# Routing rows to experts through a list of row numbers instead of through sorted rows

### What is the reference?

```python
def reference(...):
    x = attention(r, k, v, w, u)              # 4 batches x 8 heads x 768 steps of a decaying state, head size 48
    x = moe(x, w_in, w_out, g_ln)             # 3072 x 384: x @ w_in, SoLU, layer norm, @ w_out
    logits = x @ w_gate                       # 3072 tokens, 8 experts
    expert_idx = np.argmax(logits, axis=1)
    probs = np.exp(logits - logits.max(-1, keepdims=True))
    probs /= probs.sum(-1, keepdims=True) + 1e-09
    gate_w = probs[np.arange(N), expert_idx]
    for e in range(E):
        mask = expert_idx == e
        xe = x[mask]
        ye = np.maximum(xe @ w1[e], 0.0) @ w2[e]
        out[mask] = gate_w[mask, None] * ye
```

### What does the change do?

`xs` goes. The rows of a chunk are stored by SP, unsorted, in a buffer `x2r` (in the order in which the kernel makes them). What GpSimd scatters is one number a token, its row in `x2r`, into a list `order` that is laid out as `xs` was and is filled with numbers of pad rows at the start. The eight pad tiles go. After the table, ACT reads the list for each of the 33 tiles (128 numbers, one a partition) into a column of `PICK`, and GpSimd gathers the tile's rows from `x2r` by that column, with an indirect DMA.

```diff
+        NOROW = HE[:, 3 * P:3 * P + ROWS // P].bitcast(i32)
...
-        def pad_rows(eng, experts):
-            eng.wait_ge(s["padpos_ready"], 1)
-            for e in experts:
-                row = eng.value_load(PADPOS[0:1, e:e + 1], min_val=0, max_val=E * CAP - P)
-                eng.dma_start(xs[bass.ds(row, P), :], PADROW).then_inc(s["pads_out"], 16)
...
 # SP, start
+            sp.wait_ge(s["consts_f"], 1)
+            sp.dma_start(order.rearrange("(p k) o -> p (k o)", p=P), NOROW).then_inc(s["order_filled"], 16)
+            def rows_store(c):
+                sp.wait_ge(s["id_ready"], 2 * c + 2)
+                sp.wait_ge(s["gate_ready"], c + 1)
+                sp.dma_start(x2r[2 * P * c:2 * P * (c + 1), :].rearrange("(i p) x -> p i x", p=P),
+                             XO[c % 2][:, :, 0:XW]).then_inc(rows_out[c % 2], 16)
...
 # SP, in the loop over chunks, behind the loads of the chunk after
+                if g >= 2:
+                    rows_store(g - 2)
...
 # SP, end of the first stage
-            sp.dma_start(xs[E * CAP:ROWS, :], PADROW).then_inc(s["pad_tile_out"], 16)
+            sp.dma_start(x2r[N:N + P, :], PADROW).then_inc(s["pad_tile_out"], 16)
             sp.wait_ge(s["w2_split"], 1)
             sp.wait_ge(s["c0_ready"], NG)
             sp.wait_ge(s["kv_done"], NG)
+            rows_store(NG - 1)
             weights(1)
-            pad_rows(sp, range(E // 2))
...
 # GpSimd, scatter(c)
                     nc.gpsimd.indirect_dma_start(
-                        out=xs[:, :], out_offset=bass.IndirectOffsetOnAxis(ap=POS[c % 2][:, i:i + 1], axis=0),
-                        in_=XO[c % 2][:, i, 0:XW], in_offset=None).then_inc(scattered[c % 2], 16)
+                        out=order[:, :], out_offset=bass.IndirectOffsetOnAxis(ap=POS[c % 2][:, i:i + 1], axis=0),
+                        in_=WHERE[:, 2 * c + i:2 * c + i + 1], in_offset=None).then_inc(scattered[c % 2], 16)
...
 # GpSimd, second stage
-            pool.wait_ge(s["pads_out"], 16 * E)
...
             def load(j, q):
-                row = pool.value_load(TAB[0:1, 0, bass.ds(j, 1)], min_val=0, max_val=E * CAP)
-                pool.dma_start(XS[q][:, :], xs[bass.ds(row, P), :]).then_inc(xs_in[q], 16)
+                if isinstance(j, int):
+                    pool.wait_ge(s["picked_first"], 16 * 4) if j < 4 else pool.wait_ge(s["picked"], 16 * (JX - 4))
+                nc.gpsimd.tensor_copy(ROW[q][:, :], PICK[:, bass.ds(j, 1)]).then_inc(s["row_ready"], 1)
+                pool.wait_ge(s["row_ready"], j + 1)
+                fence(pool)
+                nc.gpsimd.indirect_dma_start(
+                    out=XS[q][:, :], out_offset=None, in_=x2r[:, :],
+                    in_offset=bass.IndirectOffsetOnAxis(ap=ROW[q][:, :], axis=0)).then_inc(xs_in[q], 16)
...
 # ACT, x2_copy(m)
-                    act.wait_ge(scattered[c % 2], 32 * (c // 2))
+                    act.wait_ge(rows_out[c % 2], 16 * (c // 2))
...
 # ACT, between the stages, ahead of rows_high(0, 0)
-            pad_rows(act, range(E // 2, E))
+            for p in range(2):
+                act.wait_ge(scattered[p], 32 * len(range(p, NG, 2)))
+            act.wait_ge(s["table_ready"], 1)
+            for j in range(JX):
+                row = act.value_load(TAB[0:1, 0, j:j + 1], min_val=0, max_val=E * CAP)
+                act.dma_start(PICK[:, j:j + 1], order[bass.ds(row, P), :]).then_inc(s["picked_first" if j < 4 else "picked"], 16)
```

More of the change, by code:

```diff
@@ L42, in build @@
     AX = mybir.AxisListType.X
-    xs = nc.dram_tensor("xs", [ROWS, XW], f32).ap()
+    x2r = nc.dram_tensor("x2r", [N + P, XW], f32).ap()
+    order = nc.dram_tensor("order", [ROWS, 1], i32).ap()
     ctx = ExitStack()
@@ L104, in build @@
         CNT, NTL, END, ROWC, SLOTW = (sb(n, [P, E]) for n in ("CNT", "NTL", "END", "ROWC", "SLOTW"))
-        PADPOS = sb("PADPOS", [P, E], i32)
+        WHERE = sb("WHERE", [P, NT], i32)
+        PICK = sb("PICK", [P, JX], i32)
+        ROW = [sb(f"ROW{q}", [P, 1], i32) for q in range(4)]
+        NOROW = HE[:, 3 * P:3 * P + ROWS // P].bitcast(i32)
         K128 = sb("K128", [P, NT])
@@ L138, in build @@
                  "rank_done", "rank_copied", "counted", "pj_ready", "pair_counted", "pos_summed", "pos_ready", "id_ready",
-                 "cnt_done", "padrow_ready", "pad_tile_out", "padpos_ready", "pads_out", "tab_step", "table_ready",
+                 "cnt_done", "padrow_ready", "pad_tile_out", "order_filled", "picked_first", "picked", "row_ready", "tab_step", "table_ready",
                  "raw_in", "first_low", "w_part_done", "w1_split", "w2_split",
@@ L146, in build @@
         scattered = [sem(f"scattered{p}") for p in range(2)]
+        rows_out = [sem(f"rows_out{p}") for p in range(2)]
         xs_in = [sem(f"xs_in{q}") for q in range(4)]
@@ L344, in scatter @@
                     nc.gpsimd.tensor_copy(XO[c % 2][:, i, DM + 1:XW].bitcast(i32), IDS[:, m:m + 1]).then_inc(s["id_ready"], 1)
-                pool.wait_ge(s["id_ready"], 2 * c + 2)
-                pool.wait_ge(s["gate_ready"], c + 1)
+                if c == 0:
+                    pool.wait_ge(s["order_filled"], 16)
                 pool.wait_ge(s["pos_ready"], c + 1)
@@ L374, in _ @@
             nc.gpsimd.iota(IDS[:, :], pattern=[[C, NG], [2 * S, 2]], base=0, channel_multiplier=1)
+            nc.gpsimd.iota(WHERE[:, :], pattern=[[P, NT]], base=0, channel_multiplier=1)
+            nc.gpsimd.iota(NOROW, pattern=[[0, ROWS // P]], base=N, channel_multiplier=1)
             nc.gpsimd.iota(HALF_ID, pattern=[[0, NT]], base=S - C, channel_multiplier=0).then_inc(s["consts"], 1)
@@ L412, in _ @@
             pool.wait_ge(s["pad_tile_out"], 16)
-            pool.wait_ge(s["pads_out"], 16 * E)
             for p in range(2):
-                pool.wait_ge(scattered[p], 32 * len(range(p, NT // 2, 2)))
-            pool.wait_ge(s["table_ready"], 1)
+                pool.wait_ge(rows_out[p], 16 * len(range(p, NG, 2)))
             def load(j, q):
-                row = pool.value_load(TAB[0:1, 0, bass.ds(j, 1)], min_val=0, max_val=E * CAP)
-                pool.dma_start(XS[q][:, :], xs[bass.ds(row, P), :]).then_inc(xs_in[q], 16)
+                if isinstance(j, int):
[6 more added lines that the diff above has]
+                    in_offset=bass.IndirectOffsetOnAxis(ap=ROW[q][:, :], axis=0)).then_inc(xs_in[q], 16)
             def store(j, q):
@@ L564, in solu @@
                     dve.wait_ge(s["lnt_done"], 2 * m)
+                else:
+                    dve.wait_ge(s["order_filled"], 16)
                 if m >= 2:
@@ L698, in _ @@
             link(nc.vector.tensor_copy(cnt[:, :], PM[0][:, 0:E]))
-            nc.vector.tensor_tensor(PADPOS[:, :], cnt[:, :], ECAP[:, :], ALU.add).then_inc(s["padpos_ready"], 1)
             link(nc.vector.tensor_tensor(CMP, cnt[:, :].unsqueeze(2).to_broadcast([P, E, NT]),
@@ L783, in wct_copy @@
                 if k == 0:
-                    act.wait_ge(s["consts_f"], 1)
+                    act.wait_ge(s["order_filled"], 16)
                 if k == 2:
```

### What does the profiler show before the change?

How to read it: one execution, slowest core, us unless ns; L and a number is a source line. 1 busy time by engine, 2 the same in 40 slices (tenths; PEclk the granted TensorE clock), 3 DMA queues, 4 the chain that set the end, 5 groups by cost and what they waited for, 6 DMA issues and landing times.

```text
span 873.7 us, 24998 instructions
## 1 busy us (share of the span) xinstructions
PE 736.6 (84%) x10051; PEld 650.3 (74%) x10052; DVE 462.9 (53%) x836; ACT 300.0 (34%) x574; POOL 353.1 (40%) x367
## 2 busy tenths in 40 slices
PE   0587788988888898898989960799899999999994
PEld 0466677877777787787878850698789988899894
DVE  2663668687786868687686546036434624510000
ACT  4113133323232333423234430244344444444441
POOL 6622123231333313533334221256455656554552
PEclk9996899999999999999899995799999999999998
DMA  9514050532507054153500027333334434211100
GB/s 258 115 22 89 3 111 11 120 69 62 130 2 189 31 111 76 55 102 102 129 21 2 21 78 237 129 110 108 105 110 138 144 117 141 72 43 43 36 24 10
DMA packets 28984, 75.92 MB, mean 87 GB/s; under 512 B 3738, under 2 KB 14277, under 8 KB 27744
## 3 DMA queue, kind: packets, MB, share of 16 engines
q1 hardware_dynamic: 22688, 57.83, 25.3%
q0 software_dynamic: 5632, 15.99, 5.9%
q10 hardware_dynamic: 576, 0.79, 0.3%
HBM read 63.36 MB, written 12.62 MB: 87 GB/s over the span
## 4 chain that ended last, share of the span: by engine, by line
PE 44%; issue 23%; DMA 15%; POOL 8%; DVE 5%; ACT 3%; SPq 2%; POOLq 1%; DVEq 0%; ACTq 0%
PE PH L1243 12%; PE PL L1265 12%; DMA RAW<-in_rk_rows 10%; PE PH L1073 5%; PE PL L987 4%; PE PM L1106 3%; PE PL L1251 2%; DMA RAW<-in_w 2%; POOL RAW L307 2%; POOL RAW L305 2%; DVE A L521 1%; PE PL L1045 1%; POOL LNT L440 1%; DMA RAW<-in_u_rows 1%; DMA RKW<-xs 1%
## 5 line engine op out<-in xcount | busy, mean ns | idle before, releaser
L1265 PE MATMUL PL<-WB,LNT 128*128 x744 | 140.5, 345 | 4.8 <-issue 2.4
L1243 PE MATMUL PH<-WB,XT 128*128 x558 | 140.3, 405 | 3.1 <-POOL XT L432 3.1
L1265 PEld LDWEIGHTS PL<-WB,LNT 128*128 128x128 f32 x744 | 131.3, 192 | 6.1 <-issue 6.1
L1106 PE MATMUL PM<-WB,LNT 128*128 128x394 f32 x576 | 121.4, 362 | 13.5 <-DVE LNT L579 7.7
L987 PE MATMUL PL<-RKW 48*64 48x32 f32 x4608 | 89.4, 228 | 50.4 <-DVE A L521 32.6
L987 PEld LDWEIGHTS PL<-RKW 48*64 48x64 f32 x4608 | 81.3, 144 | 64.3 <-issue 43.5
L1073 PE MATMUL PH<-WB,XT 128*128 128x512 f32 x432 | 118.4, 421 | 9.1 <-DVE XT L549 9.0
L1243 PEld LDWEIGHTS PH<-WB,XT 128*128 128x128 f32 x558 | 104.1, 191 | 27.1 <-issue 3.8
L725 DVE CAST WB<-RAW 128x512 fp32r<-128x512 f32 x84 | 47.0, 574 | 135.7 <-PE PH L1243 78.5
L1106 PEld LDWEIGHTS PM<-WB,LNT 128*128 128x128 f32 x576 | 106.7, 197 | 16.2 <-issue 8.9
L440 POOL TENSOR_TENSOR LNT<-HE,LNT 128x512 fp32r<-128x512 f32 x62 | 82.1, 1345 | 61.6 <-ACT HE L949 61.3
(11 more groups left out here) (154 smaller groups left out, 1005.2 us busy)
## 6 DMA issues: line engine op xcount, KB each, us to landing
RAW<-in_w SPq DMA_DIRECT2D x32, 768.0 KB, 4.6
RKW<-in_rkw SPq DMA_DIRECT2D x24, 576.0 KB, 7.4
RAW<-in_rk_rows SPq DMA_DIRECT2D x12, 768.0 KB, 12.4
RKW<-xs POOLq DMA_DIRECT2D x33, 193.0 KB, 2.7
V<-in_v SPq DMA_DIRECT2D x12, 384.0 KB, 10.6
RKW<-in_w_in SPq DMA_DIRECT2D x1, 1536.0 KB, 12.0
RAW<-in_w_out SPq DMA_DIRECT2D x1, 1536.0 KB, 15.3
xs<-A SPq DMA_DIRECT2D x5, 193.0 KB, 3.3
```

Source lines behind the costliest of these rows:

```text
L1106: last = nc.tensor.matmul(X2, LNT[x][:, j * P:(j + 1) * P], WOUT[w][:, j, :], start=(j == 0 and (x, w) == PARTS[0]), stop=(j == KF - 1 and ...
L1243: last = nc.tensor.matmul(PH[:, 512 * half:512 * half + 512], XST[x][:, k * P:(k + 1) * P], WB[:, bass.ds(off + (w * WSZ + k * F + 512 * h ...
L1265: last = nc.tensor.matmul(PL[:, F + 512 * par:F + 512 * par + DM], HRT[x][:, k * P:(k + 1) * P], WB[:, bass.ds(off + ((2 + w) * WSZ + k * ...
```

### How fast was the old version?

| | |
|---|---|
| time, median of 3 runs | 877.07 us (871.57 to 882.66) |
| profiled execution, its own time | 875.38 us |
| its span | 873.7 us |
| PE busy | 736.6 us (84%) |
| POOL busy | 353.1 us (40%) |
| ACT busy | 300.0 us (34%) |
| DVE busy | 462.9 us (53%) |
| chain that ended last | PE 44%, issue 23%, DMA 15%, POOL 8% |

### What happened to the run time?

New time over old: 1.036, so slower.

The changed kernel takes 909.47 us (median of 4 runs, 906.82 to 913.30), beside 879.46 us for the kernel before (4 runs): the ratio is 1.036, 95% interval 1.031 to 1.042. It is slower, by some 30 us. All ratios here leave out runs that fell into a slower state of the chip, two of the kernel before.

The account below looks back on a forecast made before the run. The prediction took TensorE to set the pace in both stages, standing still for 23.77 us between them. It summed 877 + 20 (reads between the stages) + 1 (gathers) = 898 us, with a range of 881 to 911 us.

Parts of the forecast that it names:

- 33 reads of the list in ACT's stream: Between the stages, ahead of ACT's first `rows_high`: 33 reads take 36 to 45 us, putting 17 to 25 us on the path.
- two terms: Between the stages: the price of a read, 1.1 to 1.4 us, and ACT's start on the list, at about 528 us.
- the 8 that the prediction's numbers gave: Between the stages: last scatter issued at 524.95 us, landing some 2.8 us later, so ACT starts reading at about 528 us.
- That the first rows could come earlier without the pad tiles: Between the stages: GpSimd no longer waits for the pad tiles, so the first rows could come earlier; no size given.
- The gathers: Second stage: a copy and indirect DMA, about 1 us, replace a 0.57 us load; mostly hidden, 1 us added.
- In the first stage the scatter still takes GpSimd's time for 128 rows, and SP stores the same bytes: nothing either way.: First stage: GpSimd's scatter time and SP's stored bytes stay the same, so no change in time.

### Why the prediction had the direction and the main cause, and which step failed

The measured outcome is a kernel 1.036 times slower (909.47 us beside 879.46 us). The forecast was 898 us, slower, with a range of 881 to 911 us: the direction was right, the median lies near the upper end of the range, and the loss of some 30 us was half as large again as the 21 us forecast.

**Main cause: 33 reads of the list in ACT's stream.** The prediction said that they stand ahead of ACT's first copy of the second stage and would hold it up by 17 to 25 us. That is what happened, and it is two thirds of the loss. They took 33.9 us in a row, the first tile's transposes were done at 563.9 us, and the copy behind them started at 584.21 us. With 29 of the 33 reads moved to SP, behind the second expert's weights, the stretch between the stages fell from 47.1 to 26.7 us (27.6 before) and the kernel took 888.67 us (1.019 times before). On top of another edit (the store of the rows issued by GpSimd), the same move took it from 904.45 to 883.87 us with both timed side by side. So the reads cost 20 to 21 us.

That 19.6 us came out, where 20 had been forecast, is in part luck: two terms were off in opposite directions. The reads took 1.03 us apiece, not 1.1 to 1.4. ACT could start only 12.2 us after its last copy of the first stage (`x2_copy`) instead of the 8 that the prediction's numbers gave, since the last scatter took 7.24 us to land, not 2.8. That the first rows could come earlier without the pad tiles came to almost nothing: TensorE's first transposes ran 25.9 us behind that copy, 26.6 us before.

**The gathers.** The prediction held that a gather in place of a load stays hidden behind its lead, at a cost of 1 us. Right: the second stage took 324.7 us, 1.5 us less than before, though GpSimd was busy there for 189.8 instead of 168.5 us.

**The step that failed: "In the first stage the scatter still takes GpSimd's time for 128 rows, and SP stores the same bytes: nothing either way."** In the profiled execution the first stage ended 17.2 us later, 3.1 us of it in the part before the first chunk's positions (VectorE's list of where the chunk's tokens go). From the first to the tenth chunk's positions it took 353.3 us, and 354.2 us in a second kernel with the same first stage, where it had been 339.2: 14 to 15 us in a term that was put at nothing. The prediction counted instructions and bytes, and left out what the DMAs do to their neighbours. What the runs show of it:

- Scatters of four-byte numbers, added to the kernel before and to nothing else, made that stretch 17.4 us longer and the kernel's time 1.022 times that of before (1.014 to 1.031). So the small scatters are enough for a loss like the one seen. There they came on top of the scatters of rows; in the changed kernel they take their place, and their share of its loss isn't shown.
- They delay what comes behind them on the DMA engines. With the numbers added to the kernel before, the scatters of rows behind them landed in 10.7 us instead of 3.6. In the changed kernel the loads of the next chunk's r, k and w landed in 9.7 us instead of 8.4. With the numbers scattered after those loads they landed in 8.1 us; with the numbers in place and the store of the rows moved behind the loads or to GpSimd, they took 10 to 11 us. The Trainium skill states, on the page "DMA: Bandwidth & Descriptors" under "Specifications", that below 512 B the DMA engine reads, modifies and writes. No run here changed the size alone, so it isn't shown that this is the reason for the delays. The same page of the Trainium skill, under "Issuing engines are not separate DMA queues", has it that DMAs of all issuing engines run on the same 16 engines and interleave. The trace agrees: loads of SP's landed in 10.2 us with GpSimd's scatters ahead of them and in 8.1 us with these behind them.
- Most of the longer stretch is TensorE's own time: 312.6 us busy instead of 302.0 for the same matmuls, at a granted clock of 0.92 instead of 0.96. What lowered the clock is not shown by a run.
- The store on SP is worth some 6 us of the stretch: with GpSimd issuing it, the stretch was 347.6 and 347.0 us in two kernels. In the times this is 4.8 us, within their uncertainty. The store waits for its chunk's gate and holds up what stands behind it in SP's stream: in two chunks the first expert's weights, and behind them the loads of the next chunk, which were issued 15.5 and 17.2 us behind the chunk's positions instead of 7.4. The first of these chunks took 40.2 us instead of 36.3. That isn't all that the store does: still on SP but behind the loads, without this delay, it left the stretch at 353.8 us.

What stays open: with the reads moved, the store issued by GpSimd and the numbers scattered behind the loads, the stretch was 343.5 us, 4.3 us longer than before, and the kernel still took 1.014 (1.004 to 1.023) times the time of before. Moving the numbers gained 3.5 us in the stretch of one trace and nothing that the times show. So of the loss that is left beside the reads and the store it isn't shown how much is the numbers' and by which way.

### What carries over to other kernels?

A row of small DMA issues costs its engine's time even where each transfer is trivial: count the issues that stand ahead of the first instruction the next stage needs, at their price in the trace (about 1 us for a register load and an issue), and put only those there that the first tiles need. Fewer bytes in a scatter need not make it cheaper to its neighbours: here the loads behind the scatters landed in 8.4 us with rows of 1,544 bytes, and in 9.7 to 11.1 us with numbers of 4 bytes; look at what the DMA queue does next. An issue that waits for something late also holds up every issue behind it in its engine's stream. And where a kernel's time hangs on a stage with its engines nearly full, compare stretches between fixed marks and the granted clock in them, before a difference of a few microseconds is put down to an edit.

### What did the runs show of the hardware that was not expected?

The matmuls behind a short wait of TensorE can run at the lower clock, so that more than the wait is lost. In the kernel before, TensorE waited 0.98 us in one chunk, and the 12 matmuls behind the wait took 2.44 us (start, us, engine, line, operation, idle before):

```profile
201.31 0.48 PE L987 MATMUL PL<-RKW 48*64 48x32 f32 x18 [0.98 <-issue]
201.72 2.44 PE L1106 MATMUL PM<-WB,LNT 128*128 128x394 f32 x12
```

At the same place in the changed kernel it waited 1.81 us, and the same matmuls took 3.77 us:

```profile
205.59 0.48 PE L1009 MATMUL PL<-RKW 48*64 48x32 f32 x18 [1.81 <-issue]
206.00 3.77 PE L1128 MATMUL PM<-WB,LNT 128*128 128x394 f32 x12
```

The granted clock around them, in the changed kernel (same columns as the stretches above):

```profile
202.50:206.00 3.50, 1.69 (x69) 1.37 (x67) 1.48 (x5) 1.81 (x3) 0.00 (x0) 1.00 0.87 207
206.00:209.40 3.40, 3.40 (x17) 3.40 (x13) 2.43 (x4) 0.00 (x0) 1.09 (x1) 0.60 0.41 164
209.40:212.00 2.60, 2.60 (x12) 2.10 (x11) 0.00 (x0) 0.59 (x1) 2.52 (x2) 0.87 0.00 0
```

It falls from the full 2.4 GHz to the lower level of 1.2 GHz for most of the stretch behind the wait (mean 0.60 of full), and is on the way back in the next (0.87); in the kernel before it stayed at 1.00 there. A wait that was 0.8 us longer was followed by 1.3 us more for the same matmuls. The kernel before has such places too: behind waits of 1.65 and 1.34 us in two later chunks the same 12 matmuls took 3.59 and 3.94 us, at clocks of 0.63 and 0.56. It isn't so each time: with the store issued by GpSimd, a wait of 2.90 us was followed by 2.42 us. And it is a small part of the longer first stage: all matmuls of this line took 92.0 us in the steady run instead of 89.9, of 10.6 us more in all. That the waits are the reason is read from the traces, not shown by a run.
